# Which engine rounds g to its high part in the second half unit of the first MLP

### Which function is being tuned?

```python
# attention, per batch and head
y[t]  = r[t] @ (state + outer(u * k[t], v[t]))
state = w[t][:, None] * state + outer(k[t], v[t])
# first MLP, on the attention's rows
h = x @ w_in                                    # [3072, 384] @ [384, 2048]
g = np.maximum(h, 0.0) + alpha * np.minimum(h, 0.0)
x = g @ w_out                                   # [3072, 2048] @ [2048, 384]
# second MLP
h = x @ w_in
g = h * np.clip(h + 3.0, 0.0, 6.0) / 6.0
out = g @ w_out
```

### What was edited?

The constant that says up to which tile g is rounded by ACT goes from 16 to 32. Tiles 16 to 31, those of unit 1 (128x256 each), are rounded by `nc.scalar.copy` inside ACT's `both_signs`, after the two ReLUs of the same tile; the `nc.vector.tensor_copy` of these tiles inside DVE's `prelu` is no longer issued. Unit 0 was rounded by ACT already, and units 2 to 6 are still rounded by DVE.

```diff
-    ROUNDED = 1 * NT
+    ROUNDED = 2 * NT
```

### What does the profiler show before the change?

One profiled execution on the slowest core, in us unless ns is written; L12 is line 12 of the kernel. 1 busy time (PEld: TensorE's weight loads), 2 busy tenths in 40 slices (PEclk: granted clock), 3 DMA queues, 4 the chain that ended last, 5 costly groups with the idle time before them and its releaser, 6 DMA issues.

```text
span 957.0 us, 23777 instructions
## 1 busy us (share of the span) xinstructions
PE 939.5 (98%) x10708; PEld 786.4 (82%) x10708; DVE 591.9 (62%) x895; ACT 318.7 (33%) x628; POOL 49.4 (5%) x38
## 2 busy tenths in 40 slices
PE   7999999999999999999999999999999999999998
PEld 5889888888888888888888888888888888888887
DVE  6777958756765786397448994544445445445443
ACT  4665452434253434524332321212122212212211
POOL 0000000000000000000006760000000000000000
PEclk6899999999999999999999999999999999999999
DMA  6962071042005202500005340010010100000000
GB/s 182 280 174 56 6 221 39 4 150 78 35 25 161 79 2 79 150 35 3 2 12 190 99 130 1 1 67 0 1 66 1 36 32 0 34 1 1 34 1 33
DMA packets 19028, 59.75 MB, mean 62 GB/s; under 512 B 2448, under 2 KB 2960, under 8 KB 18928
## 3 DMA queue, kind: packets, MB, share of 16 engines
q1 hardware_dynamic: 18928, 58.25, 20.1%
HBM read 48.80 MB, written 9.44 MB: 61 GB/s over the span
## 4 chain that ended last, share of the span: by engine, by line
PE 92%; DVE 3%; ACT 2%; DMA 2%; issue 1%; SPq 0%; DVEq 0%
PE banks L1041 40%; PE banks L1057 39%; PE banks L919 6%; PE banks L987 1%; PE banks L971 1%; PE banks L946 1%; PE banks L932 1%; DMA KU<-in_k_dram 1%; PE banks L999 1%; DMA R<-in_r_dram 1%; PE banks L1075 0%; ACT Yt L499 0%; DVE pos L779 0%; DVE A L668 0%; DVE K L633 0%
## 5 line engine op out<-in xcount | busy, mean ns | idle before, releaser
L1057 PE MATMUL banks<-gh,wsp 128*128 128x512 f32 (+1 forms) x1236 | 393.6, 376 | 0.2 <-DVE gl L790 0.2
L1057 PEld LDWEIGHTS banks<-gh,wsp 128*128 128x128 f32 x1236 | 228.6, 189 | 41.9 <-DVE gl L790 0.4
L1057 PE MATMUL banks<-gl,wsp 128*128 128x512 f32 (+1 forms) x618 | 230.7, 373 | 0.0
L795 DVE SCALAR_TENSOR_TENSOR pos<-pos,banks 128x512 f32<-128x512 f32 x96 | 66.0, 688 | 174.9 <-ACT pos L549 174.9
L549 ACT ACTIVATE pos<-banks,three 128x512 f32<-128x512 f32 x96 | 66.3, 690 | 286.8 <-PE banks L1041 286.8
L1041 PE MATMUL banks<-xh_even,wsp 128*128 128x512 f32 (+1 forms) x672 | 154.8, 366 | 0.7 <-ACT xh_even L505 0.5
L779 DVE SCALAR_TENSOR_TENSOR pos<-neg,minus_slopes,pos 128x512 f32<-128x512 f32 (+1 forms) x112 | 84.8, 757 | 110.1 <-ACT pos L540 109.6
L1041 PE MATMUL banks<-xh_odd,wsp 128*128 128x512 f32 x576 | 148.6, 393 | 0.0
L1057 PEld LDWEIGHTS banks<-gl,wsp 128*128 128x128 f32 x618 | 116.7, 189 | 19.7
L1041 PEld LDWEIGHTS banks<-xh_even,wsp 128*128 128x128 f32 x672 | 114.3, 190 | 20.7 <-ACT xh_even L505 1.1
L1041 PEld LDWEIGHTS banks<-xh_odd,wsp 128*128 128x128 f32 x576 | 106.6, 188 | 22.2
(11 more groups left out here) (75 smaller groups left out, 661.4 us busy)
## 6 DMA issues: line engine op xcount, KB each, us to landing
stage<-in_w_dram SPq DMA_DIRECT2D x32, 384.0 KB, 4.9
K<-in_k_dram SPq DMA_DIRECT2D x12, 448.0 KB, 3.8
W<-in_w_dram SPq DMA_DIRECT2D x12, 448.0 KB, 4.5
R<-in_r_dram SPq DMA_DIRECT2D x12, 448.0 KB, 6.8
KU<-in_k_dram SPq DMA_DIRECT2D x11, 448.0 KB, 4.3
A<-in_r_dram SPq DMA_DIRECT2D x11, 448.0 KB, 5.4
V<-in_v_dram SPq DMA_DIRECT2D x12, 384.0 KB, 6.5
xin<-x_dram SPq DMA_DIRECT2D x6, 768.0 KB, 4.7
```

The costliest lines, as they stand in the source:

```text
L795: nc.vector.scalar_tensor_tensor(out=pos[:, j], in0=pos[:, j], scalar=6.0, in1=psum[i % HR], op0=ALU.min, op1=ALU.mult).then_inc(g_ready, 1)
L1057: last = nc.tensor.matmul(psum[YBANK + window][:, 0:n], w_[a][:, window * 128:(window + 1) * 128], g_[b], start=(f == 0 and j == 0), stop= ...
```

### How long did it take before?

| | |
|---|---|
| three timed runs | 960.87, 956.78, 960.81 us; median 960.81 |
| profiled execution, span from first to last instruction | 957.0 us (its own time is not listed apart from the three) |
| PE matmul busy | 939.5 us, 98% of the span |
| DVE busy | 591.9 us, 62% |
| ACT busy | 318.7 us, 33% |
| chain that ended last | PE 92%, DVE 3%, ACT 2%, DMA 2% |
| mean granted TensorE clock | 0.989 |

### What happened to the run time?

Run time stayed within half a per cent, up by 0.28%.

| | before | after |
|---|---|---|
| median of 20 timed runs | 959.16 us (956.78 to 961.94) | 961.68 us (960.32 to 965.60) |
| ratio after to before | | 1.0028, 95% interval 1.0018 to 1.0039 |
| profiled execution, span | 957.0 us | 963.7 us |
| PE / DVE / ACT busy | 939.5 / 591.9 / 318.7 us | 941.4 / 587.5 / 324.3 us |

The kernel after is slower by 0.28%, about 2.5 us. The two profiled spans differ by more, 6.7 us, but 4.7 us of that lie ahead of the first tile that the change touches (g of tile 16 is begun at 87.97 us before and at 92.68 us after). The instructions up to there are the same, and between 60 and 88 us the mean granted clock was 0.88 of full speed (2.4 GHz) in the trace of after and 1.00 in that of before.

What follows compares the result with a forecast made beforehand. TensorE was taken to set the end, with VectorE sharing in it in unit 1. VectorE's handover, 1.2 us, plus held-back ScalarE work, 1.0 us, gave 2.2 us over 960.8: 963.0 us, range 957.5 to 967.5.

Steps and rivals of the forecast that it cites:

- taking 4.7 us of roundings off VectorE frees nothing: Unit 1: VectorE's next instruction, the subtraction to gl, needs gh, so VectorE stands idle while ScalarE rounds.
- a loss in this stage is not made up afterwards: Unit 1: TensorE's few gaps depend on VectorE and are never made up, since TensorE is nearly full afterwards.
- The first term: Unit 1, forming g to subtraction: 0.11 us more a tile, 1.8 us for 16, two thirds on the path, 1.2 us.
- The second term: Unit 1: ScalarE waits for g before next ReLUs and attention copies; about four delays, 1.6 us, partly absorbed: 1 us.
- The way to the other side: Unit 1: gh done before VectorE is ready, TensorE's 0.65 us gap in ten closes; 2.6 us less, 958.2 us; no separate chance.

Runs made afterwards that it cites:

- the run with ScalarE's order alone: Kernel before, VectorE still rounding; in unit 1 ScalarE waits for g and copies it into neg, unread: 61.01 us from tile 16 to 32, ratio 1.0027.

### Why was the prediction right, and what it had wrong?

**The main cause.** The kernel after is 0.28% slower (interval 0.18 to 0.39%, 961.68 against 959.16 us), mainly because ScalarE, which issues in order, now stops in front of each rounding until VectorE has formed g, and then rounds, before it comes to the ReLUs and the attention's copies that TensorE needs. With VectorE still rounding and ScalarE merely waiting for g and making a useless copy of the same size, the kernel was slower by 0.27% (0.12 to 0.41%): the same as with the change. In the traces the half unit of the change took 61.31 us from forming g of its first tile to the first tile of the next unit, 58.64 us with VectorE rounding (in a trace that hasn't the chance pause of half a microsecond of the one before), and 61.01 us with VectorE rounding and the useless copy: 2.37 of the 2.67 us lost. They are lost at two places. With three of the 16 roundings (tiles 25, 29 and 30, in front of copies that TensorE waits for) given back to VectorE, 1.61 us were gone, and the ratio was 1.0000 (0.9988 to 1.0012). With ScalarE rounding only the first seven tiles, 1.15 us were lost; there the late ReLUs make VectorE late, and TensorE waits for VectorE's results (with the ReLUs put ahead of the rounding at two of these tiles, 0.44 of the 1.29 us lost up to the eighth tile were gone).

The lines for one of these tiles, number 30, first before and then after:

```profile
138.35 0.48 DVE L779 SCALAR_TENSOR_TENSOR pos<-neg,minus_slopes,pos 128x256 f32<-128x256 f32 x1 [2.42 <-ACT pos L540]
...
139.00 1.48 ACT L499 COPY Yt<-banks 128x384 f32<-128x384 f32 x3 [0.69 <-PE banks L987]
...
140.62 0.85 PE L999 MATMUL banks<-ident,Yt 128*128 128x128 f32 x6 [0.41 <-ACT Yt L499]
```

```profile
145.05 0.49 DVE L779 SCALAR_TENSOR_TENSOR pos<-neg,minus_slopes,pos 128x256 f32<-128x256 f32 x1 [2.77 <-ACT pos L540]
...
145.57 0.41 ACT L531 CAST gh<-pos 128x256 fp32r<-128x256 f32 x1 [0.55 <-DVE pos L779]
145.88 1.47 ACT L499 COPY Yt<-banks 128x384 f32<-128x384 f32 x3
...
147.49 0.85 PE L999 MATMUL banks<-ident,Yt 128*128 128x128 f32 x6 [1.54 <-ACT Yt L499]
```

Before, ScalarE was ready and waited 0.69 us for TensorE's results; after, the copy into Yt stands behind 0.55 us of waiting and 0.31 us to the next issue, and TensorE waits 1.54 us for it in place of 0.41. The Trainium skill, page "PSUM — Partial Sum Buffer", section "Engine vs sequencer instructions", says that the queues of ScalarE and VectorE are strictly first in, first out. The trace agrees: ScalarE stood idle for 4.22 us ahead of the rounding at 103.57 us, and its next ReLU was only begun at 103.88 us. With the ReLUs of that next tile issued ahead of the rounding, they were done 2.0 us before it began (96.88 and 98.92 us in that trace), so their input had been there.

**That taking 4.7 us of roundings off VectorE frees nothing** was right. The subtraction needs the rounded value, and VectorE waits 0.47 us ahead of each of the 16, 7.5 us in all, where a rounding had taken 0.29 us. Its work fell by 1.55 us in ten (9.73 to 8.18 us, same level of the attention), and TensorE's busy time there didn't rise. That a loss in this stage is not made up afterwards was right too: over the next 13 tiles the difference stayed within 0.02 us.

**The first term was VectorE's longer handover, 0.11 us a tile, two thirds of it on the path, 1.2 us.** The size of the handover was right (0.93 to 0.96 us against 0.85), the share was not. A copy more on VectorE in the kernel before, 0.21 us a tile or 3.4 us in all, left 1.2 us at the end of the unit, about a third. By the run with ScalarE's order alone, the handover has about 0.3 of the 2.67 us. VectorE's 97% in the window looked at is one level of the attention; where VectorE waits for TensorE, a delay can be made up: before, it waited 0.77 us between tiles 18 and 19, and the 0.88 us lost by tile 18 were 0.15 us at tile 19.

**The second term was ScalarE held back, 1.0 us.** The mechanism was right, the term too small: 2.4 us by the trace, of which 0.95 us is the bare wait. Four late ReLUs of up to 0.41 us were counted. They are there but smaller: with the ReLUs drawn ahead at two tiles, VectorE came to the next g 0.2 us sooner at each. The larger part are the copies for the attention behind tiles 25, 29 and 30, about 1.6 us, for TensorE waits for those at once. The prediction names these copies, but its count is of ReLUs alone. They lie between about 124 and 150 us of the trace after; the text took unit 1 to end at 129 us, while it goes on to 143 us before, and its window of ten microseconds lay at the start of it.

**The sum** was 1.2 + 1.0 = 2.2 us, forecast 963.0 us from 960.8 us; measured +2.5 us, 961.68 from 959.16 us, as more runs put the kernel before lower. That it came so close is in part luck, for two errors offset each other: VectorE's term was too large by 0.9 us and ScalarE's too small by 1.4 us.

**The way to the other side,** TensorE's gaps closing because VectorE is freed, did not occur: VectorE never found gh ready when it came to subtract, in any of the 16 tiles, and TensorE's idle time in the half unit rose from 3.3 us (55.87 busy of 59.14) to 5.8 us (55.55 of 61.31).

### What carries over to other kernels?

An operation moved to an idle engine from between two dependent operations of a busy one freed nothing here: to gain from it, the busy engine needs independent work of that length to put in between. With such work in place, and only where nothing urgent stands behind, three moved roundings made the half unit 0.7 us shorter in one trace, which the timed runs can't tell from nothing. Look also at what stands behind it on the idle engine: an in-order engine that waits for a late operand holds back its later copies, so put the moved operation only where the next thing behind it is not awaited. A large idle share is no slack: ScalarE was busy for only 2.12 us in ten. The waits of the engine that ends last, between marks on both sides of the change, say which instruction matters.

### What did the runs show of the hardware that wasn't expected?

- A second copy of 128x256 float32 on VectorE right behind one that reads the same tile adds 0.21 us, not its 0.29 us, since it is begun ahead of the end of the first (118.52 and 118.73 us). The subtraction, which needs the rounded value, is begun 0.33 us after the rounding (98.73 and 99.06 us in the trace before).
- TensorE paused for half a microsecond inside a group of matmuls with nothing to wait for (136.08 us), in one of 14 traces. Measured against that trace, a loss over the whole unit looks 0.5 us too small. One trace alone can't carry a difference of that size.
- With 16 more copies on ScalarE in the kernel after, TensorE stood idle for 2.92 of the first 21.28 us of the unit, and in the 20 us behind them the granted clock fell to a mean of 0.93; in the kernel after, with 1.41 us idle in the same stretch, it stayed at 1.00. No price of it shows here: the tiles in the slow stretch fell behind by 0.3 us each, as the others did.
